# The factors' way out, the order of the units and the work on GpSimd in a kernel of attention and two expert layers

## The diff under test

- `pe_flush` and the flushes of VectorE: the last pair's sums are inverted before the last step of PTlo, the transpose of the factors is added to the last transposition's bank, and the copy to `invT` follows the last PTlo; before, all three followed the last addition. This is in stages A and C.
- The first three output tiles of the last batch begin with the first pair's part (`output_part(c, t, 0)`), ahead of the second pair's.
- In `SEQ_C` the units K[0], Q[0] stand among c and d's first steps, V behind them; the prologue is K, Q, V where it was V, K, Q.
- The ranks of the gate are made on GpSimd, in 18 chained steps; its exponential stands at step (0, 1, 0) instead of (0, 0, 0).
- The next batch's tokens are split on GpSimd alone, four copies and four subtractions; before, ScalarE copied and VectorE and GpSimd subtracted.

```diff
...
-        factor_rows = ptp[0][:, 384:512]
+        FACTORS = slice(384, 512)
+        factor_rows = ptp[0][:, FACTORS]
...
-        SEQ_C += [V[0], c[0], OUT[0], V[1], c[1], V[2], c[2], OUT[1], c[3], OUT[2], c[4]]
-        SEQ_C += [d_[0], V[3], OUT[3], d_[1], OUT[4], V[4], d_[2]] + K[0] + [d_[3]] + Q[0] + [d_[4]]
-        X2_STEP = 5
+        SEQ_C += [c[0], OUT[0], c[1], K[0][0], c[2], K[0][1], OUT[1], c[3], OUT[2], c[4]]
+        SEQ_C += [d_[0], V[0], Q[0][0], d_[1], Q[0][1], V[1], d_[2], OUT[3], V[2], d_[3], V[3], OUT[4], d_[4], V[4]]
...
-            SEQ_C, size, V + K[0] + Q[0], lambda x: x[0] != "OUT",
+            SEQ_C, size, K[0] + Q[0] + V, lambda x: x[0] != "OUT",
...
+        rank_step = sem("rank_step")
...
-        POOL_X2 = 3
...
+            def gate_ranks(batch):
+
+                steps = 18
+                step = [0]
+                x = ve[:, :, NQ:NV]
+                top, rank, largest = g1[:, 0, :].unsqueeze(2), gw[:, 2], gw[:, 0]
+
+                def chain(ins):
+                    step[0] += 1
+                    ins.then_inc(rank_step, 1)
+                    pool.wait_ge(rank_step, at(step[0], steps, batch))
+                    hold(pool)
+
+                chain(pool.tensor_copy(rank, rank0[:, :, :]))
+                for n in range(1, E):
+                    wins = ge[:, :, 0:E - n]
+                    chain(pool.tensor_tensor(wins, x[:, :, 0:E - n], x[:, :, n:E], ALU.subtract))
+                    chain(pool.tensor_single_scalar(wins, wins, 0.0, ALU.is_ge))
+                    chain(pool.tensor_tensor(rank[:, :, n:E], rank[:, :, n:E], wins, ALU.add))
+                    chain(pool.tensor_tensor(rank[:, :, 0:E - n], rank[:, :, 0:E - n], wins, ALU.subtract))
+
+                chain(pool.tensor_single_scalar(largest, rank, 0.5, ALU.is_lt))
+                chain(pool.tensor_tensor(largest, largest, x, ALU.mult))
+                chain(pool.tensor_tensor(largest[:, :, 0:2], largest[:, :, 0:2], largest[:, :, 2:4], ALU.add))
+                chain(pool.tensor_tensor(top, largest[:, :, 0:1], largest[:, :, 1:2], ALU.add))
+                chain(pool.tensor_single_scalar(gw[:, 3], rank, 1.5, ALU.is_lt))
+                assert step[0] == steps
+                pool.tensor_tensor(gw[:, 0], x, top.to_broadcast([P, NT, E]), ALU.subtract).then_inc(gate_in, 1)
+
+            for e_ in range(E):
+                last = pool.memset(rank0[:, :, e_], float(E - 1 - e_))
+            last.then_inc(c_consts, 1)
+            pool.wait_ge(c_consts, 9)
...
+                if kind != "first":
+
+                    pool.wait_ge(gate_step, at(0, 5, d))
+                hold(pool)
+                gate_ranks(d)
...
-                        for j in range(POOL_X2):
+
+                        pool.wait_ge(phC.filled, at(units(phC, kind, Q[1][1])[0].end, phC.per, d))
+                        hold(pool)
+                        for j in range(DT):
+                            pool.tensor_copy(x2hi[:, j:j + 1, 0:S], xTv[:, bass.ds(at(DT + j, DT, d), 1), :]).then_inc(x2_hi, 1)
+                        for j in range(DT):
...
-        def pe_transpose(pe, ph, d, m):
+        def pe_transpose(pe, ph, d, m, factors=None):
...
+            if factors is not None:
+
+                pe.wait_ge(ph.inverted, factors)
+                last = pe.transpose(ptp[n % 2][:, FACTORS], inv[:, :], identf[:, :])
...
-                pe_transpose(pe, ph, d, m)
+                pe_transpose(pe, ph, d, m, 2 * d if m == LAG - 1 else None)
...
-            pe_factor_rows(pe, ph, 2 * d).then_inc(ph.transposed, 1)
...
-                pe.wait_ge(x2_lo, at(POOL_X2, DT - POOL_X2, count))
-                pe.wait_ge(x2_lo_pool, at(-POOL_X2, POOL_X2, count))
+                pe.wait_ge(x2_lo_pool, at(-DT, DT, count))
...
-                wait_x2(count)
+                very_first = isinstance(count, int) and count == 1 and x == K[0][0]
+                if not very_first:
+                    wait_x2(count)
                 for j in range(DT):
+                    if very_first:
+
+                        pe.wait_ge(x2_lo, j + 1)
+                        pe.wait_ge(w_cut, j + 1)
...
-                first = isinstance(count, int) and count == 1
-                if not first:
-                    wait_x2(count)
+                wait_x2(count)
...
-                    if first and t == 0:
-
-                        pe.wait_ge(x2_lo, j + 1)
-                        pe.wait_ge(w_cut, j + 1)
...
+                output_part(c, t, 0)
+                output_part(c, t, 1).then_inc(phC.filled, c.banks)
+
+            def output_part(c, t, u):
                 ts = slice(t * P, (t + 1) * P)
-                for u in range(2):
-                    last = product(pe, bank_of(c)[:, 0:DM], (yhi[u][:, ts], ylo[u][:, ts]),
-                                   (woh[:, u, :], wol[:, u, :]), u == 0, u == 1)
-                last.then_inc(phC.filled, c.banks)
+                return product(pe, bank_of(c)[:, 0:DM], (yhi[u][:, ts], ylo[u][:, ts]),
+                               (woh[:, u, :], wol[:, u, :]), u == 0, u == 1)
...
+                    pe.wait_ge(w_cut, DT + 2)
...
-                    pe.wait_ge(w_cut, DT + (1 if x[0] == "K" else 2))
+                    if x[0] == "Q":
+                        pe.wait_ge(w_cut, DT + 1)
...
-            for x, c in phC.plan["flush"]:
+
+            early = phC.plan["flush"][:3]
+            for x, c in early:
+                wait_slot_free(pe, phC, c, 0)
+                pe.wait_ge(y_lo, 2 * B - 1)
+                output_part(c, x[1], 0)
+            for x, c in early:
+                pe.wait_ge(y_lo, 2 * B)
+                output_part(c, x[1], 1).then_inc(phC.filled, c.banks)
+            for x, c in phC.plan["flush"][3:]:
...
-                act.activation(wvh[:, j, :], wv_raw[:, j, :], ACT.Copy).then_inc(w_hi, 1)
-            for hi_, raw in ((wkh, wk_raw), (wqh, wq_raw), (woh, wo_raw)):
+                act.activation(wkh[:, j, :], wk_raw[:, j, :], ACT.Copy).then_inc(w_hi, 1)
+            for hi_, raw in ((wqh, wq_raw), (wvh, wv_raw), (woh, wo_raw)):
...
-                        if x[1:] == (0, 0, 0):
+                        if x[1:] == (0, 1, 0):
...
-                        if x[1:] == (1, 1, 3):
+                        if x[1:] == (1, 1, 4):
                             scaled(d, 0, at(1, 2, d))
-                        step = NT * (2 * x[1] + x[2]) + x[3] - X2_STEP
-                        if 0 <= step < DT and kind != "last":
-
-                            x2_split(d + 1, step)
...
-        def dve_factor_rows(dve, ph, d, u, done, count):
+        def dve_factor_rows(dve, ph, d, u, done, count, bank=ptp[0]):
...
-            dve.tensor_copy(invT[:, :], factor_rows[0:2 * NT, :]).then_inc(ph.inv_rows, 1)
+            dve.tensor_copy(invT[:, :], bank[0:2 * NT, FACTORS]).then_inc(ph.inv_rows, 1)
...
+                if m == LAG - 1:
+                    dve_invert(dve, phA, D_A, 0)
+            dve_factor_rows(dve, phA, D_A, 0, phA.pt_hi, 20 * D_A, ptp[1])
...
-            dve_invert(dve, phA, D_A, 0)
-            dve_factor_rows(dve, phA, D_A, 0, phA.transposed, 20 * D_A + 2)
...
-                weight_low(j + 1, wvl[:, j, :], wv_raw[:, j, :], wvh[:, j, :])
-            for n, (lo_, raw, hi_) in enumerate(((wkl, wk_raw, wkh), (wql, wq_raw, wqh), (wol, wo_raw, woh))):
+                weight_low(j + 1, wkl[:, j, :], wk_raw[:, j, :], wkh[:, j, :])
+            for n, (lo_, raw, hi_) in enumerate(((wql, wq_raw, wqh), (wvl, wv_raw, wvh), (wol, wo_raw, woh))):
...
-            GATE = 17
-            x = ve[:, :, NQ:NV]
-            top, total = g1[:, 0, :], g1[:, 1, :]
+            GATE = 5
+            total = g1[:, 1, :]
...
-            def gate_ranks(batch, kind):
...
-                wait_values(dve, kind, batch)
+            def gate_weights(batch):
...
-                rank = gw[:, 2]
-                chain(dve.tensor_reduce(top, x, AX.X, ALU.max))
-                chain(dve.tensor_copy(rank, rank0[:, :, :]))
-                for n in range(1, E):
-                    chain(dve.tensor_tensor(ge[:, :, 0:E - n], x[:, :, 0:E - n], x[:, :, n:E], ALU.is_ge))
-                    chain(dve.tensor_tensor(rank[:, :, n:E], rank[:, :, n:E], ge[:, :, 0:E - n], ALU.add))
-                    chain(dve.tensor_tensor(rank[:, :, 0:E - n], rank[:, :, 0:E - n], ge[:, :, 0:E - n],
-                                            ALU.subtract))
-                chain(dve.tensor_single_scalar(gw[:, 3], rank, 1.5, ALU.is_lt))
-                dve.tensor_tensor(gw[:, 0], x, wide(top), ALU.subtract).then_inc(gate_in, 1)
-
-            def gate_weights(batch):
-
-                chain = chain_of(batch, 12)
...
-            for e_ in range(E):
-                dve.memset(rank0[:, :, e_], float(E - 1 - e_))
-            gate_ranks(0, "first")
-            for x_, c in phC.plan["prologue"][NT:]:
+            for x_, c in phC.plan["prologue"][:-NT]:
...
-                        if (u, h, i) == (0, 0, 2):
```

(15 more changed lines are left out.)

## The computation

```python
def reference(q, k, v, s, moe_U, moe_V, moe_w_ch1, moe_w_ch2, w_gate, wq, wk, wv, wo):
    # 1: attention, q k v 4 x 8 x 576 x 64, causal, with a bias from the cumulated sum of max(s, 0)
    cum = cumsum(maximum(s, 0))
    scores = q @ k.T / 8 + minimum(-(cum[..., :, None] - cum[..., None, :]), 0)
    x = softmax(where(causal, -1e9, scores)) @ v         # 4 x 576 x 512 with the heads side by side
    # 2: mixing of tokens and channels
    u = x + (x.T @ moe_U @ moe_V).T                      # rank 32
    x = u + maximum(u @ moe_w_ch1, 0) @ moe_w_ch2        # 512 -> 2048 -> 512
    # 3: four attention experts of width 64, two of them chosen for each token
    logits = x @ w_gate
    w = softmax over the two largest logits of each token, 0 for the other experts
    return sum(w[:, :, e, None] * (softmax(causal((x @ wq[e]) @ (x @ wk[e]).T / 8)) @ (x @ wv[e]) @ wo[e])
               for e in range(4))                        # 4 x 576 x 512
```

## Baseline

| | |
|---|---|
| median of 3 runs | 1022.09 us (1021.63 to 1028.9) |
| the profiled execution: time, span of the core | 1024.05 us, 1022.2 us |
| busy in the span: TensorE (PE), VectorE (DVE), ScalarE (ACT), GpSimd (POOL) | 910.1, 511.2, 454.8, 163.0 us |
| busy from 820 to 890 us, in stage C: PE, DVE, ACT, POOL | 60.25, 43.55, 41.81, 8.80 us of 70.00 |
| granted TensorE clock there, and from 1000 to 1022.2 us | 0.90, 0.77 of full speed |
| a load into KX on the chain that ended last | 3.99 us, after 0.63 us of issue |

### One profiled run, no edit

The page is one execution under the profiler, slowest core; times in us unless marked ns, Lnnn a source line. Parts: engine busy times, 40 slices in busy tenths (PEclk is TensorE's granted clock), DMA queues, the critical chain, the costliest instruction groups (busy, mean ns, idle before and its releaser), DMA issues.

```text
span 1022.2 us, 16696 instructions
## 1 busy us (share of the span) xinstructions
PE 910.1 (89%) x5228; PEld 767.9 (75%) x5228; DVE 511.2 (50%) x1338; ACT 454.8 (44%) x1158; POOL 163.0 (16%) x151
## 2 busy tenths in 40 slices
PE   7999999989838999999999999999878889778884
PEld 4777777777636888888888888889877768767763
DVE  4787888888728533311221131121446674756661
ACT  3778787777715332111111011011337465566562
POOL 3536354444120000000000000000012020020000
PEclk9999999999969999999999999999988889999897
DMA  8556555564201232300000000000000111112111
GB/s 201 149 142 155 133 150 138 140 150 111 64 12 42 64 122 74 72 0 1 1 1 1 1 1 1 1 0 2 1 24 24 36 36 59 30 39 62 44 59 59
DMA packets 94852, 61.31 MB, mean 60 GB/s; under 512 B 68288, under 2 KB 76720, under 8 KB 94800
## 3 DMA queue, kind: packets, MB, share of 16 engines
q1 hardware_dynamic: 93600, 60.33, 22.3%
q10 hardware_dynamic: 1200, 0.30, 0.1%
HBM read 41.53 MB, written 4.92 MB: 45 GB/s over the span
## 4 chain that ended last, share of the span: by engine, by line
PE 76%; DVE 8%; issue 7%; ACT 3%; DMA 3%; POOL 1%; SPq 0%; DVEq 0%; ACTq 0%; POOLq 0%
PE slot L786 10%; PE slot L788 9%; PE slot L787 9%; PE ptp L830 7%; PE ptp L786 7%; PE ptp L788 7%; PE ptp L787 7%; PE O L856 6%; PE slot L810 4%; PE slot L811 4%; DMA KX<-QK 2%; PE slot L908 2%; DVE QK L1435 1%; PE ptp L840 1%; PE slot L814 1%
## 5 line engine op out<-in xcount | busy, mean ns | idle before, releaser
L1113 ACT ACTIVATE Pb<-biased,row_min 64x576 f32<-64x576 f32 (+4 forms) x240 | 144.8, 603 | 120.1 <-DVE row_min L1365 118.4
L1565 DVE SCALAR_TENSOR_TENSOR hlo<-ptp,hhi 128x512 fp32r<-128x512 f32 (+1 forms) x80 | 51.0, 638 | 282.6 <-ACT hhi L1253 282.6
L1253 ACT ACTIVATE hhi<-ptp 128x512 fp32r<-128x512 f32 (+1 forms) x80 | 44.4, 555 | 325.3 <-PE ptp L788 325.3
L830 PE MATMUL ptp<-identf,Pb 128*128 128x128 f32 (+1 forms) x720 | 116.5, 272 | 38.2 <-issue 36.6
L1376 DVE TENSOR_TENSOR PTlo<-ptp,PThi 128x320 fp32r<-128x320 f32 (+4 forms) x240 | 116.1, 484 | 22.2 <-ACT PThi L1126 18.7
L810 PE MATMUL slot<-QK 128*128 128x288 f32 (+4 forms) x288 | 103.2, 363 | 20.4 <-DMA KX<-QK 18.7
L830 PEld LDWEIGHTS ptp<-identf,Pb 128*128 128x128 f32 (+1 forms) x720 | 74.5, 144 | 59.2 <-issue 53.2
L786 PE MATMUL ptp<-uhi,w1hi 128*128 128x512 f32 (+1 forms) x320 | 118.2, 369 | 0.0
L787 PE MATMUL ptp<-ulo,w1hi 128*128 128x512 f32 (+1 forms) x320 | 118.1, 369 | 0.0
L786 PE MATMUL slot<-hhi,w2hi 128*128 128x512 f32 (+1 forms) x320 | 117.9, 368 | 0.3 <-DVE hlo L1565 0.3
L788 PE MATMUL ptp<-uhi,w1lo 128*128 128x512 f32 (+1 forms) x320 | 118.0, 369 | 0.0
(11 more groups left out here) (158 smaller groups left out, 1786.2 us busy)
## 6 DMA issues: line engine op xcount, KB each, us to landing
KX<-QK SPq DMA_DIRECT2D x48, 288.0 KB, 3.9
ncum<-neg_cum SPq DMA_DIRECT2D x32, 288.0 KB, 3.9
norm<-factors SPq DMA_DIRECT2D x48, 144.0 KB, 3.1
qkn<-in_q SPq DMA_DIRECT2D x32, 128.0 KB, 3.1
vn<-in_v SPq DMA_DIRECT2D x32, 128.0 KB, 3.0
w1raw<-in_moe_w_ch SPq DMA_DIRECT2D x16, 256.0 KB, 2.8
w2raw<-in_moe_w_ch SPq DMA_DIRECT2D x16, 256.0 KB, 3.0
out<-osb SPq DMA_DIRECT2D x16, 256.0 KB, 2.0
```

Of the source, the lines that this page charges most:

```text
L830: last = pe.transpose(ptp[n % 2][:, j * w:(j + 1) * w], Pb[i][0:w, j * P:(j + 1) * P], identf[0:w, 0:w])
L1113: act.activation(Pb[i][0:w, 0:n], biased[0:w, m % 2, 0:n], ACT.Exp, bias=row_min[0:w, m % 10:m % 10 + 1], scale=-1.0, accum_out=row_sum[u] ...
L1565: dve.scalar_tensor_tensor(out=hlo[f % 2][:, 0:n], in0=hidden_bank(c, f), scalar=0.0, in1=hhi[f % 2][:, 0:n], op0=ALU.max, op1=ALU.subtrac ...
```

## Forecast, written ahead of the run

The prediction took TensorE as the bound, busy 910.1 of 1022.2 us. Gains of 16 + 4 + 2 + 4 = 26 us, less about 2 for GpSimd's share in VectorE's time, gave 998 us, range 988 to 1008.

## Timing with the edit

The edit saved 4.1% of the run time.

The changed kernel takes 982.66 us (median of 4 runs, 981.69 to 983.14) against 1022.42 us for the kernel before in the same comparison: a ratio of 0.9587, interval 0.9553 to 0.9621, or 39.8 us less. The forecast was 998 with 988 to 1008 as its range: the side was right, the size was not.

The account below looks back on a forecast made before the run.

Parts of the forecast that it names:

- the term for stage C: Last stage: most of 16.0 us of KX waits and 4.5 us of waits for tokens' low parts go; 16 of 20.5 counted.
- The forecast's premise: Whole kernel: TensorE bounds it, so the change wins only where TensorE stands idle, in the last stage and two drains.
- 4.5 us taken off for the next wait: Last stage: 16 of 20.5 us counted, because TensorE would partly meet the wait of the transposes for the exponentials.
- Tokens on GpSimd: Last stage: the tokens' low parts start earlier, on GpSimd, and arrive in time, removing another 4.5 us of TensorE waits.
- The early factors end the first stage: End of the first stage: the same early factors as at the kernel's end finish it about 4 us sooner.
- 4 us from the factors and 2 from the outputs at the end: Kernel's end: factors back about 4 us earlier; outputs' first parts, begun early, take 9 of 30 matmuls away, 2 us.
- Less 2 us for GpSimd's share in VectorE's time: Deduction of about 2 us: a 128x15 gate operation took 1.44 us beside a GpSimd subtraction, 0.17 otherwise.
- The feared late gate: Three batches: gate steps and token operations late on GpSimd cost about 12 us each, giving 1032 us; chance of slower 0.02.

## Looking back

### Why the prediction was right on the side and wrong on the size

The forecast was 998 us, 24 below the kernel before; the kernel got 39.8 faster. The main cause of the missing part: **the border between two batches of the last stage (C) was held by two things in a row, the gate's chain of small operations on VectorE and the load of KX (the exchanged low parts of K) behind it. The change takes both away; the forecast counted the load's waits alone, and priced them without the low clock behind them.** With the gate alone put back on VectorE, the changed kernel took 1000.79 us, 18 more; with the old order of the units put back, 997.75, 15 more.

By stages the two profiled executions differ by 41.2 us, 17.2 more than the forecast's 24. Of these, 14.4 us are stage C's prologue (its first units) and score steps (28.4 us for 16 less 2), and 2.8 the drains, the two places where a stage's last factors go out (12.8 for 10).

- *Step that failed: the term for stage C.* The forecast expected most of 16.0 us of waits for KX and 4.5 us of waits for the tokens' low parts to go, and counted 16; the prologue and the score steps gave 28.4 us (6.6 and 21.8). With the new order alone, and the gate left on VectorE, the waits for KX vanish, but the kernel gets about 4 us faster only, and its score steps do not get shorter (233.3 us for 232.3): the gate's chain now stands between the last value unit and the next batch's score minima, and TensorE waits for VectorE. With the new drains, gate and tokens on GpSimd but the old order, it takes 997.75 us, where the drains alone take 1010.88. So each of the two, order and gate, is worth 15 to 18 us with the other done; the order is worth 4 without the rest, and gate and tokens about 13 without the order.
- *Not in the sum: what VectorE did at the border.* Before, it stood 2.88 us for the last value unit and then 4.32 us in the gate's chain; from 863.32 to 870.69 it served no score minimum at all. The share of busy time (VectorE 50% of the span) hid this; the engine's own order showed it, and so did the chain that ended last, which runs through the gate's operations and then through the load of KX (4.00 us). The forecast named the gate's chain, as what stood ahead of K and Q, and gave it no price of its own.
- *Not in the sum: the clock.* The forecast's premise was that the change can win only where TensorE stands idle. In the score steps its idle time fell by 11.6 us, but its busy time fell too, by 10.2 us for as many matmuls (197.8 to 187.6). Behind each wait for KX TensorE ran at a mean granted clock of 0.50 to 0.75 for six microseconds, 23 to 35 matmuls instead of the 47 to 49 after. With 26 unused matmuls put into each of those waits of the kernel before, and nothing else, it took 6.8 us less (by the interval 3.9 to 9.2). This is a share of the gain, measured by itself in the kernel before. The Trainium skill, "TensorE: Matmul & The Clock Gate", section "What's actually happening", says that an idle array is gated to 1.2 GHz; the trace agrees, with 0.50 to 0.75 behind the waits and 1.00 where they are filled or gone.
- *4.5 us taken off for the next wait, that before the transposes:* this was right; it grew by 5.2 us (17.2 to 22.4).
- *Tokens on GpSimd, 4.5 us in the forecast's list:* with the tokens alone put back to the engines that had them, the changed kernel takes 983.05 us, no difference that can be told. The wait for tokens goes with the order too: the first unit that needs them now stands behind the second step of the third group, not ahead of its first, and with the new order alone no wait for them is left.
- *The early factors end the first stage, 4 us in the forecast:* stage C began 8.8 us earlier in the changed kernel's execution and 6.4 with the drains alone. The copy of the factors was 5.8 us earlier (279.33 for 285.16), since ten products that took 3.01 us at a granted clock of 0.55, and 2.2 us of addition, inversion and transposition behind them, no longer stand ahead of it. The store to DRAM behind it took 1.21 us for 2.68. That was not chance alone: in stage A it took 1.21 or 1.22 us in all five kernels with the early copy and 2.68 to 2.85 in the three without. Why is not shown.
- *4 us from the factors and 2 from the outputs at the end:* 6.3 us with the drains alone, as forecast (the last 21 matmuls took 6.7 us where 30 had taken 8.6). In the changed kernel's profiled execution it was 4.0: the copy was 4 us sooner behind the last PTlo, but the store took 3.09 us for 1.23, and the 21 matmuls took 7.9 us, because 13 of them took 0.43 us or more after the wait for the factors, where 7 had before.
- *Less 2 us for GpSimd's share in VectorE's time:* GpSimd does stretch VectorE, and this term is not priced by any run. In the changed kernel an operation of 128x5 took 1.12 us beside GpSimd's subtractions (0.17 in the shortest of four), and a product of 128x576 took 1.34 us (0.76 in the median). These are lines of its timelines of GpSimd, VectorE and TensorE:

```profile
865.66 5.53 POOL L822 TENSOR_TENSOR x2lo<-xT,x2hi 128x576 fp32r<-128x576 f32 x4
...
870.09 1.12 DVE L1684 TENSOR_SCALAR g<-g 128x5 f32<-128x5 f32 x1
...
872.74 1.34 DVE L1482 TENSOR_TENSOR y<-summed,norm 128x576 f32<-128x576 f32 x1
...
875.04 0.66 PE L874 MATMUL ptp<-identf,Pb 128*128 128x128 f32 x2 [3.79 <-issue]
```

  From 869.20 to 874.11 VectorE again served no score minimum: the gate's weights are still its work. TensorE waited 3.79 us there, and ran at a granted clock of 0.56 from 875 to 881 us. So the border is relieved, not free. The run with the tokens put back leaves three of the four subtractions on GpSimd, so it does not price this term. The feared late gate did not come: GpSimd's chained steps ended at 860.70 and ScalarE took the gate's exponential at 867.67 without waiting for them.

What is not settled: how the 28.4 us divide between the gate's chain, the load and the clock, since taking away either the wait or the chain changes the clock too; what the gate gives without the tokens in the old order; and why the store at the very end took 3.09 us in the changed kernel and 2.99 with the old order put back, and 1.22 or 1.23 in the six other kernels.

### What to carry to other kernels

Where two things hold the same border, their prices do not add: about 4 us for the order without the gate, about 13 for gate and tokens without the order, about 27 for all (39.8 less the 12.8 of the drains). Before pricing the removal of a wait, read what each engine does in its own order in that stretch, and ask which of them would end the wait next. And price a wait of TensorE with the low clock behind it: count matmuls in a stretch behind the wait and in one without it.

### What the runs showed of the hardware

- Filling four waits of TensorE with matmuls whose results nobody reads made the kernel 6.8 us faster, by the clock behind the wait (before, 35 matmuls in six microseconds at 0.75; with the wait filled, 48 at 1.00).
- Operations of 128x5 to 128x20, chained through a semaphore, cost about 0.4 us each on GpSimd (mostly 0.20 to 0.27 of work) and about 0.21 on VectorE; 18 of them still fitted in 8 us where nothing waited for them.
- The same store of 10 x 128 values to DRAM took 1.21 to 1.23 us in eleven of the sixteen cases at the ends of stages A and C in the eight traces, and 2.68 to 3.09 in the other five. In stage A it went with the place of the copy before it: long in all three kernels with the late copy, short in all five with the early one.
- A gate operation that takes 0.17 us on VectorE took 1.44 us and ended with GpSimd's subtraction beside it, at 868.88 and 868.85. The Trainium skill, "SBUF — State Buffer", section "Who interferes with whom", says that a VectorE instruction with two SBUF inputs contends with a GpSimd instruction that reads SBUF, and that the order of issue decides which of them blocks; the trace of the kernel before agrees: GpSimd's began first, at 867.26, and VectorE's at 867.44 was the long one.
